# First network of an attention and two-layer kernel: transposes beside the scores, exponentials and normalisation in odd links

**Profiler page.** The page is one execution under the profiler, slowest core; times in us unless marked ns, Lnnn a source line. Parts: engine busy times, 40 slices in busy tenths (PEclk is TensorE's granted clock), DMA queues, the critical chain, the costliest instruction groups (busy, mean ns, idle before and its releaser), DMA issues.

```text
span 603.6 us, 9001 instructions
## 1 busy us (share of the span) xinstructions
PE 590.7 (98%) x3312; PEld 471.7 (78%) x3312; DVE 469.1 (78%) x843; ACT 318.1 (53%) x628; POOL 261.0 (43%) x236
## 2 busy tenths in 40 slices
PE   8898899999999999999999999999999999999997
PEld 6677677777777778888887878888888888888885
DVE  5988888877665665778888799999976776777675
ACT  5956666547566543433343655545644444644452
POOL 6757777772222221366767334453322122222210
PEclk9999999999999999999999999999999999999999
DMA  9998231112111000132333100000100000100001
GB/s 318 333 365 238 74 112 52 39 40 56 43 40 46 27 1 0 53 89 87 105 105 87 36 0 1 0 2 1 71 0 1 0 2 0 71 1 1 1 0 70
DMA packets 29035, 38.72 MB, mean 64 GB/s; under 512 B 10816, under 2 KB 15424, under 8 KB 28992
## 3 DMA queue, kind: packets, MB, share of 16 engines
q1 hardware_dynamic: 28992, 38.15, 20.2%
HBM read 34.21 MB, written 3.15 MB: 62 GB/s over the span
## 4 chain that ended last, share of the span: by engine, by line
PE 92%; DVE 5%; issue 2%; ACT 1%; DVEq 0%
PE ps L708 43%; PE ps L668 15%; PE ps L670 14%; PE ps L669 14%; PE ps L645 2%; PE ps L609 2%; PE ps L629 1%; DVE probs L978 1%; PE ps L734 1%; DVE probs L989 1%; DVE arg L1019 1%; ACT L893 0%; DVE arg L1021 0%; DVE arg L1013 0%; DVE turns L1010 0%
## 5 line engine op out<-in xcount | busy, mean ns | idle before, releaser
L668 PE MATMUL ps<-x_hi,win_hi 128*128 128x512 f32 x384 | 153.8, 400 | 0.0
L670 PE MATMUL ps<-x_hi,win_lo 128*128 128x512 f32 x384 | 150.5, 392 | 0.0
L669 PE MATMUL ps<-x_lo,win_hi 128*128 128x512 f32 x384 | 150.1, 391 | 0.0
L497 POOL TENSOR_TENSOR g_lo<-g_raw,g_hi 128x512 fp32r<-128x512 f32 x45 | 64.4, 1430 | 171.9 <-ACT g_hi L856 171.9
L493 POOL TENSOR_TENSOR g_lo<-arg,g_hi 128x512 fp32r<-128x512 f32 x48 | 72.9, 1518 | 93.1 <-ACT g_hi L853 93.0
L910 ACT ACTIVATE arg<-arg,bias_halfpi 128x512 f32<-128x512 f32 x48 | 34.7, 724 | 118.1 <-DVE arg L1021 118.0
L668 PEld LDWEIGHTS ps<-x_hi,win_hi 128*128 128x128 f32 x384 | 72.1, 188 | 18.3 <-issue 2.2
L670 PEld LDWEIGHTS ps<-x_hi,win_lo 128*128 128x128 f32 x384 | 72.1, 188 | 16.3
L669 PEld LDWEIGHTS ps<-x_lo,win_hi 128*128 128x128 f32 x384 | 72.2, 188 | 15.1
L708 PE MATMUL ps<-g_hi,wout_hi 128*128 128x512 f32 x192 | 76.9, 401 | 0.0
L708 PE MATMUL ps<-g_hi,wout_lo 128*128 128x512 f32 x192 | 75.4, 393 | 0.0
(11 more groups left out here) (93 smaller groups left out, 985.1 us busy)
## 6 DMA issues: line engine op xcount, KB each, us to landing
win_raw<-w_in_dram SPq DMA_DIRECT2D x32, 256.0 KB, 2.8
wout_raw<-w_out_dram SPq DMA_DIRECT2D x32, 256.0 KB, 3.1
k_t<-k_dram SPq DMA_DIRECT2D x8, 400.0 KB, 7.7
v_rows<-v_dram SPq DMA_DIRECT2D x4, 768.0 KB, 8.2
keys_ring<-kw_dram SPq DMA_DIRECT2D x16, 192.0 KB, 2.8
v_ring<-vw_dram SPq DMA_DIRECT2D x16, 192.0 KB
out_dram<-result SPq DMA_DIRECT2D x12, 256.0 KB, 2.2
q_ring<-q_dram SPq DMA_DIRECT2D x16, 128.0 KB, 2.6
```

Source lines behind the costliest of these rows:

```text
L497: nc.gpsimd.tensor_tensor(g2_lo[n % 3][:], g_raw[n % 2][:], g2_hi[n % 3][:].bitcast(F32), ALU.subtract).then_inc(g_lo_done, 1)
L668: nc.tensor.matmul(dst, win_hi[c][:, k, :], x_hi[t][k][:], start=(k == 0), stop=False)
L669: nc.tensor.matmul(dst, win_hi[c][:, k, :], x_lo[t][k][:], start=False, stop=False)
L670: last = nc.tensor.matmul(dst, win_lo[c][:, k, :], x_hi[t][k][:], start=False, stop=(k == KD - 1))
```

**Starting point.**

| what | value |
|---|---|
| median of three runs | 606.7 us |
| the profiled execution, its own time | 605.44 us |
| its span in the trace | 603.6 us |
| TensorE busy | 590.7 us (98%) |
| VectorE busy | 469.1 us (78%) |
| ScalarE busy | 318.1 us (53%) |
| GpSimd busy | 261.0 us (43%) |
| chain that ended last | TensorE 92%, VectorE 5%, issue 2%, ScalarE 1% |
| one link's sine (line 910) | 0.72 us mean |
| last two steps of a reduced argument (lines 1019, 1021) | 0.69 and 0.43 us at their shortest, 1.04 mean for the first |
| granted TensorE clock | 0.9 or more of full speed in all 40 slices |

**Task.**

```python
def attn(q, k, v):                       # 2 x 8 heads x 768 x 64
    k_sum = k.reshape(B, H, nb, 32, D).max(axis=3)
    v_sum = v.reshape(B, H, nb, 32, D).mean(axis=3)
    scores_l = scale * q @ k.T, kept where |i - j| < 16
    scores_s = scale * q @ k_sum.T + log(32)
    a = softmax(concat[scores_l, scores_s])
    return a @ concat[v, v_sum]

def moe(x, w_in, w_out):                 # first network, 1536 x 512 -> 2048 -> 512
    h = x @ w_in
    return (h * cos(h)) @ w_out

def moe2(x, w_in, w_out):                # second network
    h = x @ w_in
    return (h * tanh(softplus(h))) @ w_out
```

**Change tried.**

- TensorE: in even links behind the first, the transposes of pair `j` move from behind the first product to ahead of it, directly behind the scores of pair `j+1`. They now wait only for their own pair's masks; the wait for the masks of the pair behind goes to the weighing of values (and to the copy on ScalarE). The scores of the third late pair leave the opening and join the common order.
- VectorE: masks come first in every even link. The normalisation moves from ahead of the odd link's argument reduction into it, between its second and third step. Four sums of keys go to links 2, 4, 6 and 8 in place of 3 to 6.
- ScalarE: the even link's sine goes ahead of the exponentials, which move to the odd link behind the copy of `x_hi`; the two table loads move with them.

```diff
 # TensorE, transpose_probs / weigh_values
                 if j > FIRST:
-                    pe.wait_ge(masked, NB * min(j + 2, PAIRS))
+                    pe.wait_ge(masked, NB * (j + 1))
...
                     pe.wait_ge(vw_in[j % 2], 32 * ((j - FIRST) // 2 + 1))
+                if j > FIRST:
+                    pe.wait_ge(masked, NB * min(j + 2, PAIRS))
...
             transpose_probs(FIRST)
-            scores(FIRST + 2)
...
             def ahead_of_first(n):
                 j = FIRST + n // 2
-                if 2 < n < MIX and n % 2 == 0 and j + 1 < PAIRS:
-                    scores(j + 1)
+                if 0 < n < MIX and n % 2 == 0:
+                    if j + 1 < PAIRS:
+                        scores(j + 1)
+                    transpose_probs(j)
...
-            def behind_first(n):
-                if 0 < n < MIX and n % 2 == 0:
-                    transpose_probs(FIRST + n // 2)
...
-                behind_first(n)
 # ScalarE
+                if FIRST < j < PAIRS - 1:
+                    act.wait_ge(masked, NB * (j + 2))
                 nc.scalar.copy(probs_t_tile(j)...)
...
             for n in range(STEPS):
                 j = FIRST + n // 2
-                if 0 < n < MIX and n % 2 == 0 and j + 1 < PAIRS:
-                    nc.scalar.preload_act_table(ACT.Exp)
-                    copy_probs_t(j)
-                    exponentials(j + 1)
+                if n == 0:
+                    nc.scalar.preload_act_table(ACT.Sin)
                 if 1 < n < MIX and n % 2 == 1:
                     x_hi_part(j)
+                    if j + 1 < PAIRS:
+                        nc.scalar.preload_act_table(ACT.Exp)
+                        exponentials(j + 1)
+                if 0 < n < MIX and n % 2 == 0:
+                    copy_probs_t(j)
                 if n >= 1:
                     g_hi_part(n - 1)
...
-                if 0 < n < MIX and n % 2 == 0 and j + 1 == PAIRS:
-                    copy_probs_t(j)
-                if n < MIX and n % 2 == 0 and j + 1 < PAIRS:
+                if 1 < n < MIX and n % 2 == 1 and j + 1 < PAIRS:
                     nc.scalar.preload_act_table(ACT.Sin)
 # VectorE
-                    dve.wait_ge(pt_mm, j - 1)
+                    dve.wait_ge(pt_mm, j - 1 if j < FIRST + 2 else j)
...
-                if n == 3:
-                    mask_scores(FIRST + 3)
+                if 1 < n < MIX and n % 2 == 1 and FIRST + n // 2 + 1 < PAIRS:
+                    normalise(FIRST + n // 2 + 1)
...
-                if 4 < n < MIX and n % 2 == 0 and j + 1 < PAIRS:
+                if 0 < n < MIX and n % 2 == 0 and j + 1 < PAIRS:
                     mask_scores(j + 1)
                 if n >= 1 and not tile_ends(n - 1, LAG1):
                     g_cos(n - 1)
-                if n == 1:
-                    mask_scores(FIRST + 2)
                 if 1 < n < MIX and n % 2 == 1:
                     x_lo_part(j)
-                    if j + 1 < PAIRS:
-                        normalise(j + 1)
                 reduce_argument(n)
                 if n == 0:
                     normalise(FIRST + 1)
-                if 3 <= n < 3 + NP:
-                    sum_keys(1, n - 3)
+                if n % 2 == 0 and 2 <= n < 2 + 2 * NP:
+                    sum_keys(1, n // 2 - 1)
```

**After the run.** New time over old: 0.9933, so faster.

| | before | after |
|---|---|---|
| median | 606.5 us (6 runs, 606.05 to 607.58) | 602.35 us (6 runs, 602.01 to 603.02) |
| ratio | | 0.9933, 95% interval 0.9922 to 0.9943 |
| the profiled execution, its own time | 605.44 us | 602.3 us |
| its span | 603.6 us | 600.2 us |

The account below looks back on a forecast made before the run. TensorE was taken to bound the changed stage. From 606.7 us, 3.95 (early waits), 0.7 (later waits) and 0.8 (transposes) came off and 1.0 (late normalisation) was added: 602.25, predicted as 602.3 us, range 599.8 to 606.0.

Parts of the forecast that it names:

- The early waits of 3.95 us go: TensorE's waits of 1.26 and 0.61 us at the weighing of values and 2.08 us at transposes vanish: 3.95 us saved.
- Small waits in later pairs, 0.7 us: TensorE's smaller waits at transposes in some later pairs, 0.21 us in one set, go: 0.7 us taken for all.
- Transposes beside the scores save 0.8 us of a possible 1.3: On TensorE, the first matmul behind the transposes saves 0.09 us for 15 pairs, 1.3 us; 0.8 counted.
- The normalisation just misses the transposes in the early pairs, for about 1 us: On VectorE, normalisation has about 3.3 us to end and just fails in early pairs: about 1 us lost in all.
- The other side: Slower kernel, chance 0.13: exponentials, normalisation and transposes outlast TensorE's two links; 15 pairs wait 0.5 us, ending near 609 us.

**Why the prediction was right, and where its mechanism needs mending.**

The main cause of the 4.15 us is that TensorE no longer loses time at the attention steps of the first network: its waits of 1.26, 0.61 and 2.08 us there are gone. In the two profiled executions, whose spans differ by 3.4 us, the stage from the weighing of the ninth pair's values to the last pair's became 3.9 us shorter.

Behind those waits stood a loop of ScalarE and VectorE in which TensorE has no step. ScalarE loads the table of exponentials, copies the transposed probabilities, takes the exponentials, loads the table of sines and takes the even link's sine. VectorE, idle until that sine is there (13.8 us in all between 38 and 140 us), multiplies by it, normalises, and reduces the next arguments; ScalarE, idle in its turn, takes the odd sine and loads the table of exponentials again. From one load of that table to the next this took 13.77 us and then 13.46 to 13.49 us in the first five turns (44.24 to 111.92 us), where TensorE's undisturbed pairs, of two links each, stand 13.07 to 13.12 us apart. So TensorE had to wait, here for one step of the loop and there for another. Before the change, ScalarE ahead of the weighing that waited 0.61 us, and VectorE ahead of the transposes that waited 2.08 us:

```profile
56.76 0.72 ACT L910 ACTIVATE arg<-arg,bias_halfpi 128x512 f32<-128x512 f32 x1 [5.19 <-DVE arg L1021]
...
58.01 1.28 ACT L893 ACT_TABLE_LOAD   x1
59.30 0.59 ACT L823 COPY probs_t<-ps 120x512 f32<-120x512 f32 x1
```

```profile
71.58 0.27 DVE L978 CUSTOM_DVE_ANT_0 probs<-ps,mask 128x120 f32<-128x120 f32 x1
```

The copy stood behind a table load, and the load behind a sine for which ScalarE had been idle for 5.19 us. The last mask of the pair behind ended at 71.85 us (71.58 + 0.27), and the transposes began at 71.96. After the change the first five turns took 12.97 to 12.99 us (48.43 to 113.34 us), no more than TensorE's 13.0 us for a pair, and it was VectorE that waited for TensorE.

The three parts of the change were also measured apart and in mixtures. TensorE's part alone (transposes beside the scores, waiting for their own pair's masks only) took 604.42 us: the loop's turns still took 13.47 us and more and VectorE was idle for the sines for the same 13.8 us, but no transposes waited, only weighings for the copy, 4.5 us in 7 waits. VectorE's part alone (masks first, normalisation inside the odd reduction, sums of keys in even links) took 606.07 us: no weighing waited for the copy, though the table load still stood ahead of it, but the transposes waited 8 times, for 3.8 us. With these two parts together the kernel took 604.47 us: the turns took 13.72 to 13.77 us, and six sets of transposes in a row waited for the normalisation. So while ScalarE's old order stood, the waits moved from one step to another and the loop stayed. ScalarE's part (even sine ahead of the exponentials, which go to the odd link) opens it, but not alone: with it alone the kernel took 610.77 us, and with only the normalisation left ahead of the odd reduction 604.85 us; in both, VectorE was idle between 38 and 140 us for 17.3 us, for the exponentials that the normalisation needs. ScalarE's and VectorE's parts together, with the transposes at their old place, took 603.42 us, the fastest mixture, though its interval (0.9934 to 0.9970 of the time before) overlaps that of TensorE's part alone (0.9944 to 0.9984). Done alone, the three parts had 0.9964, 0.9981 and 1.0078 of the time before: added up, a loss of 0.23%, where all three gave a gain of 0.67%.

ScalarE's part also has a price, at the change of token tile. Against the kernel that lacks this part alone, in one profile of each, the first seven distances between weighings became 4.36 us shorter (90.04 to 85.68 us), and the next three, which span the change of tile, 1.82 us longer (39.05 to 40.87 us); the exponentials come a link later in the new order, and there the transposes waited 0.38, 0.24 and 1.05 us for the normalisation.

Step by step:

- **"The early waits of 3.95 us go, since the copy no longer stands behind a table load and the transposes no longer need the later pair's masks."** Right in sum. The masks are shown as the cause of the wait of 2.08 us: with TensorE's part alone it went, and those for the copy stayed (1.73 and 0.68 us). The table load is not the whole cause of the other two: with ScalarE's part alone the waits of 1.26 and 0.61 us went, but they also went with VectorE's part alone, with the load still ahead of the copy. The prediction took the waits one by one, each with a cause of its own, and did not name the loop on which all of them hang. Nor did it see that ScalarE's part by itself is a loss: it moves the exponentials to the odd link, where a normalisation ahead of the reduction then held VectorE for up to 2.51 us at a time, and the wait at the transposes grew to 2.74 us.
- **"Small waits in later pairs, 0.7 us."** About right: three pairs before stood 13.38, 13.45 and 13.52 us apart (from scores to scores) where the undisturbed ones stood 13.08, 1.1 us in all.
- **"Transposes beside the scores save 0.8 us of a possible 1.3."** The mechanism held, the size was low: undisturbed pairs, 13.07 to 13.11 us apart with the transposes between the products, stand 13.00 to 13.02 us apart with them beside the scores, some 0.08 us each and about 1.2 us for 15. With the transposes put back between the products the kernel took 603.42 us, 1.1 us over the full change; the two intervals (0.9934 to 0.9970 and 0.9922 to 0.9943) overlap, so the timing alone does not prove this share, the spacing does.
- **"The normalisation just misses the transposes in the early pairs, for about 1 us."** It does, but mis-sized and in another place: 1.9 us in four waits, of which one of 0.24 us lies early. Two of 0.38 and 0.24 us lie near 131 and 144 us, and the largest, 1.05 us, behind the change of token tile, where the exponentials themselves were late by 1.26 us.
- **"The other side: a loop of exponentials, normalisation and transposes longer than TensorE's two links."** There is such a loop, but in the kernel before, not in the changed one, and the transposes are no step of it: it is closed by the sines, the table loads and the reductions, and the transposes only wait at its side. With ScalarE's old order and the rest of the change, six early pairs in a row waited 0.65 us or more each and stood 13.75 us apart, in a time of 604.47 us. With the sine first, the loop fits into TensorE's 13.0 us for most pairs.

The errors cancelled: small waits and the transposes' place gave about 0.8 us more than forecast, the waits for the normalisation took about 0.9 us more. That the forecast of 602.3 us lies within 0.1 us of the measured 602.35 is therefore luck. After the first result I believed that ScalarE's order was the cause, and expected 601.5 to 604 us of it alone; it measured 610.77 us. A list of parts, each with a sound reason, doesn't say which of them stands without the others.

How VectorE's part divides into masks first, sums of keys and normalisation was tried for the normalisation only (it is worth 604.85 - 602.35 = 2.5 us with the rest in place); the other two were not tried apart. TensorE's and ScalarE's parts were not tried together without any of VectorE's, and the move of one set of scores out of the opening was not tried by itself.

**What to carry to other kernels.**

When one engine is full and others feed it, look for loops among the others, and write down a loop's whole length beside the full engine's time for the same stretch: here a loop of 13.75 us through ScalarE and VectorE, against TensorE's 13.0 us, cost 0.7 us a turn. Waits of the full engine that change their place from one variant to the next, while the distance between turns stays, point to such a loop. Moving one step of it can make a later step wait, so the steps that use its result (here the normalisation) have to move with it, and parts that are to be judged one by one should be timed in mixtures, not only alone. Small matmul groups that stand side by side broke up the large products once instead of twice here, which saved about 0.08 us for each pair.

**What the runs showed of the hardware.**

The normalising multiply on VectorE took from 0.66 to 1.77 us after the change. At its longest GpSimd's subtraction from SBUF had begun 0.02 us earlier; the multiply ended at 131.03 us, the subtraction at 130.52. In another pair the multiply began first, at 103.78 us, and took 0.66 us; GpSimd's subtraction, begun 0.08 us later, took 1.71 us instead of 1.28. Both begin 0.5 to 0.6 us behind the end of the same exponentials, GpSimd's by way of a cast, so a small shift decides which comes first. The Trainium skill, page "SBUF — State Buffer", section "Who interferes with whom", says that a VectorE instruction with two SBUF inputs contends with a GpSimd instruction that reads SBUF, and that the order of issue decides which one is blocked; these rows agree, in that the one that began later was the one that took longer, by 1.11 and 0.43 us.

A switch of ScalarE's function table cost 1.28 us here: in the changed kernel the load began at 125.73 us, right behind a cast that ended at 125.71, and the first exponential at 127.02. The Trainium skill, page "ScalarE: Activation LUTs", section "What ACT_TABLE_LOAD costs", gives about 1283 ns for the load, with which the trace agrees, and 1380 ns more for draining the engine, which does not show here.

The start of the ninth pair's weighing moved between 37.59 and 38.97 us in the profiles of these eight kernels; ahead of it TensorE waited for a transfer of the opening in three of them (0.7 to 1.0 us) and for a copy in four (0.39 to 1.16 us). Differences of a microsecond between the spans of single profiles are therefore not evidence here; distances within the stage leave this part out.
